# Moving spread products, zeroings, turned maxima and a division to other slots of an attention step

**Profiler page.** How to read it: one execution, slowest core, us unless ns; L and a number is a source line. 1 busy time by engine, 2 the same in 40 slices (tenths; PEclk the granted TensorE clock), 3 DMA queues, 4 the chain that set the end, 5 groups by cost and what they waited for, 6 DMA issues and landing times.

```text
span 705.2 us, 10926 instructions
## 1 busy us (share of the span) xinstructions
PE 686.9 (97%) x3773; PEld 632.5 (90%) x3773; DVE 373.8 (53%) x664; ACT 301.1 (43%) x635; POOL 213.7 (30%) x178
## 2 busy tenths in 40 slices
PE   8988999999999999989999999999999999999998
PEld 6677888888887886889999999988999999999998
DVE  4664677777878778974762534457321230230210
ACT  1555767677777867863361524221120120120210
POOL 7675665666566659000000000248000000000000
PEclk9999999999999999999999999999999999999999
DMA  7133716254350603040000000253000000000000
GB/s 227 54 77 96 202 27 177 62 140 102 100 136 21 158 0 120 31 149 1 0 0 0 0 0 1 89 181 90 1 1 24 22 0 33 11 0 33 11 11 33
DMA packets 29953, 42.69 MB, mean 61 GB/s; under 512 B 15328, under 2 KB 18144, under 8 KB 29920
## 3 DMA queue, kind: packets, MB, share of 16 engines
q1 hardware_dynamic: 29920, 42.28, 21.2%
HBM read 22.61 MB, written 3.15 MB: 37 GB/s over the span
## 4 chain that ended last, share of the span: by engine, by line
PE 82%; DVE 9%; issue 3%; POOLq 2%; ACT 2%; DMA 1%; SPq 1%; DVEq 0%; ACTq 0%
PE ps_s L1040 8%; PE ps_s L1042 8%; PE ps_s L1041 8%; PE ps_v L1042 8%; PE ps_v L1041 8%; PE ps_v L1040 8%; PE ps_v L932 7%; PE ps_s L908 4%; PE ps_s L909 3%; PE ps_x L885 3%; DVE halfmax L1258 3%; PE ps_s L841 2%; PE ps_x L1040 2%; PE ps_x L1041 2%; PE ps_x L1042 2%
## 5 line engine op out<-in xcount | busy, mean ns | idle before, releaser
L1258 DVE TENSOR_REDUCE halfmax<-ps_x 128x1 f32<-128x384 f32 x186 | 101.3, 553 | 53.3 <-PE ps_x L885 52.0
L548 POOL TENSOR_TENSOR plo<-whole,phi 128x768 fp32r<-128x768 f32 x42 | 76.6, 1825 | 58.0 <-ACT phi L655 56.7
L885 PE MATMUL ps_x<-k,q 128*128 128x384 f32 (+1 forms) x186 | 88.9, 479 | 3.2 <-DVE halfmax L1258 3.1
L817 ACT ACTIVATE h2h<-ps_s 128x384 fp32r<-128x384 f32 x48 | 23.6, 492 | 155.3 <-PE ps_s L1042 155.3
L932 PE MATMUL ps_v<-probs,vones 128*128 128x384 f32 x200 | 80.9, 491 | 0.1
L908 PE MATMUL ps_s<-q,k 128*128 128x384 f32 x192 | 70.9, 369 | 0.0
L1452 DVE SCALAR_TENSOR_TENSOR h2l<-ps_s,h2h 128x384 fp32r<-128x384 f32 x48 | 26.8, 558 | 74.6 <-ACT h2h L817 74.6
L909 PE MATMUL ps_s<-q,k 97*128 97x384 f32 (+1 forms) x192 | 65.3, 340 | 0.0
L1042 PE MATMUL ps_v<-h2h,c2l 128*128 128x384 f32 x192 | 64.1, 334 | 0.0
L1040 PE MATMUL ps_s<-uh,c1h 128*128 128x384 f32 x192 | 64.1, 334 | 0.0
L1041 PE MATMUL ps_s<-ul,c1h 128*128 128x384 f32 x192 | 64.1, 334 | 0.0
(11 more groups left out here) (183 smaller groups left out, 1716.3 us busy)
## 6 DMA issues: line engine op xcount, KB each, us to landing
stage<-in_w_ch SPq DMA_DIRECT2D x8, 768.0 KB, 4.5
k<-kh SPq DMA_DIRECT2D x28, 192.0 KB, 3.2
q<-qh SPq DMA_DIRECT2D x28, 192.0 KB, 3.5
qraw<-in_q_t SPq DMA_DIRECT2D x8, 384.0 KB, 4.5
kraw<-in_k_t SPq DMA_DIRECT2D x8, 384.0 KB, 4.9
vones<-in_v SPq DMA_DIRECT2D x16, 192.0 KB, 4.3
out_t<-result SPq DMA_DIRECT2D x16, 192.0 KB, 1.9
k<-kl SPq DMA_DIRECT2D x14, 192.0 KB, 3.9
```

Of the source, the lines that this page charges most:

```text
L548: pool.tensor_tensor(plo[k % 2][:, :], whole[k % 2][:, :], f32(phi[k % 2][:, :]), ALU.subtract).then_inc(plo_done, 1)
L885: pe.matmul(rough_bank(q, n), q1[i][h][r, t * P:(t + 1) * P], k1[i][h][r, half * HALF:(half + 1) * HALF], start=True, stop=True).then_inc( ...
L1258: dve.tensor_reduce(halfmax[:, n // 2, n % 2:n % 2 + 1], rough_bank(q, n), AX.X, ALU.max).then_inc(halfmax_ready, 1)
```

**Old kernel.**

- median of 3 runs: 701.06 us (700.95 to 704.27)
- profiled execution, its own time: 706.99 us
- its span in the trace: 705.2 us
- granted TensorE clock, mean: 0.993
- busy: PE, DVE, ACT, POOL: 97%, 53%, 43%, 30% of the span
- chain that ended last: PE 82%, DVE 9%

**Computes.**

```python
q_assign = np.argmax(np.einsum('bhsd,hcd->bhsc', q_n, c_n), axis=-1)   # 16 clusters
k_assign = np.argmax(np.einsum('bhsd,hcd->bhsc', k_n, c_n), axis=-1)
mask = q_assign[:, :, :, None] == k_assign[:, :, None, :]
scores = np.where(mask, scale * q @ k.T, -1e9)
scores = scores - np.max(scores, axis=-1, keepdims=True)
attn = np.exp(scores)
attn = attn / (np.sum(attn, axis=-1, keepdims=True) + 1e-09)
attn_out = np.matmul(attn, v)          # batch 2, 8 heads, 768 tokens, 64 columns
```

**Modification.** On TensorE the spread product of the first half moves from the end of slot 7 to slot 8, that of the second half from slot 8 to slot 9; VectorE zeroes the halves in slots 8 and 9 instead of 7 and 8. The turning of the next pair's maxima in slot 10 goes behind that slot's scores on TensorE, and the copying of the turned rows goes behind that slot's exponentials on ScalarE. Of VectorE's six divisions, the second goes from slot 4 to slot 6, the fourth from 9 to 10 and the fifth from 10 to 11.

```diff
 # ScalarE
                 if n == 4:
                     max_rows(p, i, 1)
-                if n == 10 and back:
-                    max_rows(q, 1 - i, 0)
                 if n < SLOTS - 1:
                     exps(p, n + 1, cut)
+                    if n == 10 and back:
+                        max_rows(q, 1 - i, 0)
 # TensorE
-                if n == 10 and back:
-                    if front:
-                        pe.wait_ge(q_zeroed, 2 * (q + 1) + 2)
-                    max_rows(q, 0)
                 between(0)
                 for half in range(2):
                     if n < SLOTS - 1:
...
                 if front and n == KC - 1:
                     masks(q + 1)
-                if front and n == 8:
-                    spread(q + 1, 1)
+                if n == 10 and back:
+                    if front:
+                        pe.wait_ge(q_zeroed, 2 * (q + 1) + 2)
+                    max_rows(q, 0)
+                if front and n in (8, 9):
+                    spread(q + 1, n - 8)
...
-                if front and n == 7:
-                    spread(q + 1, 0)
 # VectorE
-        DIVIDE_AT = ((2, 0), (4, 1), (7, 0), (9, 0), (10, 0), (11, 2))
+        DIVIDE_AT = ((2, 0), (6, 1), (7, 0), (10, 0), (11, 0), (11, 2))
-        ZERO_AT = ((7, 2), (8, 2))
+        ZERO_AT = ((8, 2), (9, 2))
```

**Forecast.** The prediction took TensorE, nearly without idle time, as the bound; six steps each waiting 0.9 us gave 5.4 us, so about 5 us more than before: 706.0 us, range 700.0 to 709.5.

**Outcome.** New time over old: 1.0127, so slower.

The changed kernel took 711.14 us (median of 4 runs, 710.15 to 715.14) beside 702.32 us for the kernel before on the same chip (median of 4, 700.95 to 704.27): ratio 1.0127, 95% interval 1.0092 to 1.0161, slower by 8.8 us. The profiled execution took 710.33 us, with a span of 708.5 us.

A forecast was written before the change was run, and what follows sets the result against it.

The forecast's parts named there:

- GpSimd's two starts: On GpSimd: the query's high part starts 0.58 us after the second zeroing, the low part 0.57 us after that high part.
- The forecast's terms for the zeroing: Second zeroing: half maximum before it from 197.92, about 0.38 us to its start, 0.56 each for both, end near 199.35.

**Why the prediction had the direction right and the size too small.**

The main cause of the loss is the later zeroing: GpSimd, which waits for it, makes the low parts of the probabilities late, and TensorE waits in turn. This is most of the 5.0 us that steps 1 to 5 lost, of 8.8 in all. The second cause, 2.8 us in a single step, is a division that the change puts beside a long GpSimd subtraction; the prediction had counted nothing for it.

The changed kernel took 711.14 us against 702.32, a ratio of 1.0127. The forecast was 706.0 us, some 5 us above the 701.06 us that the kernel before had shown by then; 1.3 us of the miss is this lower base. Of the 8.8 us the traces place 7.8 in steps 1 to 6 (a step is one pair of heads, numbered from 0): 0.87 us in each of steps 1 to 4 (3.5 us), 1.5 us in step 5 and 2.8 us in step 6. The remaining 1.0 us stays unassigned. The two profiled executions are only 3.3 us apart (spans of 705.2 and 708.5 us): step 0 was 0.5 us longer, but what lies ahead of it was 2.9 us shorter, and what lies behind step 6 was 2.1 us shorter. Over the eight traces of this case, changed or not, the part ahead took 46.8 to 50.7 us and the part behind 429.2 to 431.8, while the mean of steps 1 to 4 was 33.19 and 33.20 us in the two traces that work alike there.

**The late zeroing, right in mechanism and nearly in size.** The prediction said that the second zeroing, one slot later, would end 2.2 us later, that GpSimd would then make the query's high part late and after it, in program order, the low part of the last cut probabilities, and that TensorE would wait about 0.9 us for that in each of six steps. In step 4 of the trace, counted from the step's start, the zeroing ended 2.35 us later than before. The low part was there at 202.89 us on the time axis of the kernel before (203.13 on its own; forecast 203.1), because GpSimd's two starts took 0.39 and 0.32 us where the forecast had kept 0.58 and 0.57. The value product went about 0.7 us late. (The forecast's terms for the zeroing add to 199.42 us and not to 199.35; nothing hangs on it.) Another 0.14 us the step already ran behind at its last score products; together that is nearly all of the 0.87 us by which a step grew. With only GpSimd's order turned round, the low part ahead of the query's high part, and everything else as the change has it, steps 1 to 4 fell from 33.19 to 32.45 us (32.32 before) and the kernel's ratio from 1.0127 to 1.0080. That the spread products gain nothing where they leave, and put one pass into the next slot, was right too: the score product that waits for an exponential went at the same place in the step, 194.38 against 194.43 us, and the 0.13 us that remained with GpSimd's order turned round is about the 0.17 us that the prediction gave this pass.

In step 5 the same delay cost 1.5 us, by a second way that the prediction did not have. The low part put first took 0.57 us off it. The rest lies in TensorE's wait for a half maximum, 1.09 us instead of 0.42: GpSimd, late from the query's parts, is late with its next subtraction, and the multiply of a division ends 0.15 us behind that one. The wait stayed at 0.99 us with the low part first and the divisions in their old slots, and was 0.44 us with the spread products and zeroings alone put back. That the multiply carries the delay is read from the trace; no run took it out.

**The divisions, the step that failed.** "Turned maxima and divisions move time on engines that have room; I count nothing for them" was right for the maxima (with them alone moved the ratio was 0.9996, interval 0.9974 to 1.0018) and wrong for the divisions. VectorE has room on average (busy for 53% of the span), but the multiply of a division, which reads two operands from SBUF, did not run beside a GpSimd subtraction that reads SBUF: it takes 0.29 us alone, and all 102 in the eight traces that started with more than 0.3 us of a subtraction left ended 0.15 us after it. The move from slot 10 to slot 11 put the fifth division at the start of GpSimd's first weight subtraction of 3.45 us in step 6: the multiply took 3.40 us, the half maxima behind it came late, and TensorE waited 1.97 and 0.30 us where it had waited 1.12. After that wait the granted clock was 0.65 and 0.67 over 5 us, which by estimate is worth 5 x 0.34 = 1.7 us; with 1.15 us of longer waits this is the 2.8 us of the step. With only the fourth and fifth divisions of this one step put back, it fell from 31.52 to 28.75 us (28.71 before), at a granted clock of 1.00. The term that the prediction held at nothing was thus 2.8 us in this step, nearly a third of the loss.

The trace of the kernel before held the warning: its sixth multiply took 1.17 us in each of steps 1 to 4 (at 172.16, for one, beside a subtraction that ended at 173.17), 1.29 us in step 5 and 1.98 us in step 6, always under a GpSimd subtraction. The Trainium skill's page "SBUF — State Buffer", sections "Who interferes with whom" and "Summary: rules for kernel authors", says that a VectorE instruction with two SBUF inputs contends with a GpSimd instruction that reads SBUF, that the one that issues second is blocked until the first ends, and that `tensor_reduce` on this chip never contends. The traces agree: in the changed kernel multiplies took 0.50 to 3.40 us under subtractions, while the 16 reductions into `maxcol`, which read SBUF, took 167 to 168 ns in both kernels, and the half maxima, reductions from PSUM, averaged 553 ns before and 552 ns after.

**The parts don't add up.** Putting spread products and zeroings back and leaving the divisions moved gave 710.12 us (ratio 1.0097): the division moved to slot 6 then stood ahead of the first zeroing, and the second spread product waited up to 0.7 us for it. Putting only the divisions back gave 710.73 us (1.0104): step 6 was mended, but the old division in slot 9 delayed the late zeroing by another 0.3 us (steps 1 to 4 at 33.51 us). Both repairs, the low part first and the divisions back, left a ratio of 1.0036 (1.0010 to 1.0061). So in steps 1 to 4 the later zeroing and the moved divisions suit each other; in step 6, which has no zeroing, the divisions alone cost.

**What to carry to other kernels.**

Before an operation is moved on an engine with room, look at what runs on its neighbours at the new place: an engine at 53% can still be held for nearly the whole of another engine's longest instruction (3.40 of 3.45 us here), and a short multiply that stands in front of what the bottleneck waits for passes most of it on. A result made later delays everything that its consumer does after it in program order, so compare the slack of those followers with the delay. Where moves interact, undoing one of them is no measure of its cost: repair the suspected wait instead and leave the rest in place.

**What the runs showed of the hardware that was not expected.**

A VectorE multiply of 128x128 with both operands in SBUF took 3.40 us instead of 0.29 beside a GpSimd subtraction of 3.45 us, and the reciprocal of the same shape, with one operand, took 0.93 to 0.95 us throughout. A wait of 1.97 us on TensorE was followed by a granted clock of 0.65 and 0.67 over 5 us, and it fell likewise in the two other traces with a wait of 1.97 us in that place: to 0.59 and 0.71 with the spread products and zeroings back, to 0.90 and 0.50 with GpSimd's low part first. In the five traces where this wait was 1.12 to 1.16 us it stayed at 1.00.
